# Attention inputs laid out transposed by the host, in a fused attention, rational MLP and routed-expert kernel

## The edit

The host packs q, k and v into one array `heads`: for each chunk q and k with the head's dimension on the partitions (`QT`, `KT_`), and k and v with the token on the partitions. One transfer of 1 MB brings a chunk; before it was three of 256 KB. The transposes on PE and their copies on ACT go away. The decays of q and k, two multiplications a chunk on POOL, become one on v and a table `ydecay`, by which DVE multiplies the attention's output when it moves it out of PSUM (`copy_x1`, before a copy on ACT). `mm1` takes `x1_hi` with both weights ahead of `x1_lo`, and waits for `x1_lo` only then; `mm2` likewise takes all of `g_hi` ahead of `g_lo`. The router's slots move one later. In the opening, group 0 starts with the first half of `w_in`, the rest of `w_in` and most of `w_out` are split inside group 0, and all low parts of `w_out` are DVE's.

```diff
-        router_slot = {6 * c + n: (n, c) for c in range(GC) for n in range(2)}
-        attention_slot = {6 * c + (2, 3, 5)[n]: (n, c) for c in range(GC) for n in range(3)}
+        router_slot = {6 * c + 1 + n: (n, c) for c in range(GC) for n in range(2)}
+        attention_slot = {6 * c + (3, 5, 6)[n]: (n, c) for c in range(GC) for n in range(3)}
+
+        def wout_piece_at(f):
+
+            return (f + 3) // 2 if f % 2 and (f + 3) // 2 < WCH else None
...
         def load_chunk(sp, b, c):
-            for n, t in enumerate((q, k, v)):
-                src = t[bass.ds(b, 1), :, c * P:(c + 1) * P, :].rearrange("o h s d -> s (o h) d")
-                sp.dma_start(qkv[:, n], src).then_inc(qkv_in, 16)
...
+            load_first(0, QT, first_qk_in)
             sp.dma_start(cst[:, soon], const[:, soon]).then_inc(const_in, 16)
-            load_first(0, [1])
-            sp.dma_start(rat[:, 0:4], rat_a.rearrange("(o n) -> o n", o=1).to_broadcast([P, 4])).then_inc(const_in, 16)
-            sp.dma_start(rat[:, 4:6], rat_b.rearrange("(o n) -> o n", o=1).to_broadcast([P, 2])).then_inc(const_in, 16)
-            load_first(0, [2])
-            for s in looped:
-                sp.sem_inc(s, 1)
+            load_first(0, K_, first_kv_in)
+            load_first(1, QT, first_qk_in)
+            load_first(1, K_, first_kv_in)
+            sp.dma_start(ydecay[:], const[:, CONST_COLS:CONST_COLS + YDECAY_COLS]).then_inc(ydecay_in, 16)
+            for c in range(2, GC):
+                load_first(c, QT, first_qk_in)
+                load_first(c, K_, first_kv_in)
+            for i in range(WCH // 2):
+                load_win(i)
+            sp.dma_start(rat[:, 0:4], rat_a.rearrange("(o n) -> o n", o=1).to_broadcast([P, 4])).then_inc(rat_in, 16)
+            sp.dma_start(rat[:, 4:6], rat_b.rearrange("(o n) -> o n", o=1).to_broadcast([P, 2])).then_inc(rat_in, 16)
...
+            load_wout(0)
+            load_wout(1)
+            for i in range(WCH // 2, WCH):
+                load_win(i)
+            sp.wait_ge(y_ready, opened(1))
+            load_chunk(sp, 0, GC)
             for c in range(1, GC):
-                load_first(c)
-            for i in range(WCH):
-                load_piece(i)
+                sp.wait_ge(y_ready, opened(c + 1))
+                load_wout(2 * c)
+                load_wout(2 * c + 1)
...
-            pe.wait_ge(const_in, CONST_IN)
...
-            def transposes(g, c):
-                src = source(g, c)
-                pe.wait_ge(qk_scaled, opened(at(g, 2 * GC, 2 * c + 2)))
-                if not (isinstance(g, int) and g == 0):
+            def scores(g, c):
+                if isinstance(g, int) and g == 0:
+                    pe.wait_ge(first_qk_in[c], 16)
+                else:
+                    pe.wait_ge(att_in, opened(16 * at(g - 1, GC, c + 1)))
                     pe.wait_ge(state_ready, opened(at(g, GC, c)))
                     pe.wait_ge(x1_copied, opened(at(g, GC, c)))
                 if not (isinstance(g, int) and g < 2):
                     pe.wait_ge(logit_copied, opened(at(g - 2, GC, c + 1)))
...
-            def scores(g, c):
-                qT, kT, _ = buffers_of(g, c)
-                pe.wait_ge(qkT_copied, opened(at(g, 2 * GC, 2 * c + 2)))
+                qT, kT = transposed(g, c, QT), transposed(g, c, KT_)
...
-                    pe.wait_ge(first_v_in[c], 16)
-                else:
-                    pe.wait_ge(qkv_in, opened(48 * at(g - 1, GC, c + 1)))
+                pe.wait_ge(v_scaled, opened(at(g, GC, c + 1)))
...
 
 
             def mm1(g, f):
+                opening = isinstance(g, int) and g == 0
                 if f == 0:
-                    pe.wait_ge(x1_lo_ready, opened(at(g, GC, GC)))
-                if not (isinstance(g, int) and g == 0 and f < 2):
+                    pe.wait_ge(x1_hi_ready, opened(at(g, GC, GC)))
+                if not (opening and f < 2):
                     pe.wait_ge(act_done, opened(at(g, FT, f - 1)))
-                if isinstance(g, int) and g == 0 and f == FT // 2:
-                    pe.wait_ge(win_lo_done, WCH)
+                if opening and f % (FT // 2) == 0:
+                    pe.wait_ge(win_hi_done, WCH // 2 if f == 0 else WCH)
                 fs = slice(f * P, (f + 1) * P)
-                terms = [(wt[:, kk, fs], xt[:, kk, :])
-                         for wt, xt in ((win_hi, x1_hi), (win_hi, x1_lo), (win_lo, x1_hi)) for kk in range(KT)]
-                for n, (wt, xt) in enumerate(terms):
-                    t = nc.tensor.matmul(bank_h[f % 2][:], wt, xt, start=(n == 0), stop=(n == len(terms) - 1))
+                for n, (wt, xt) in enumerate(((win_hi, x1_hi), (win_lo, x1_hi), (win_hi, x1_lo))):
+                    if n == 1 and opening and f == 0:
+                        pe.wait_ge(win_lo_pool, 2)
+                        pe.wait_ge(win_lo_dve, 2)
+                    if n == 1 and opening and f == FT // 2:
+                        pe.wait_ge(win_lo_dve, WCH - 2)
+                    if n == 2 and f == 0:
+                        pe.wait_ge(x1_lo_ready, opened(at(g, GC, GC)))
+                    for kk in range(KT):
+                        t = nc.tensor.matmul(bank_h[f % 2][:], wt[:, kk, fs], xt[:, kk, :],
+                                             start=(n == 0 and kk == 0), stop=(n == 2 and kk == KT - 1))
                 t.then_inc(h_ready, 1)
 
             def mm2(g, f):
-                pe.wait_ge(g_lo_ready, opened(at(g, FT, f + 1)))
+                pe.wait_ge(g_hi_ready, opened(at(g, FT, f + 1)))
                 if f == 0:
                     pe.wait_ge(x2_copied, opened(at(g, GC, 0)))
                 for c in range(GC):
-                    cs = slice(c * P, (c + 1) * P)
-                    for n, (gt, wt) in enumerate(((g_hi, wout_hi), (g_hi, wout_lo), (g_lo, wout_hi))):
-                        t = nc.tensor.matmul(acc[c][:], gt[:, f % 2, cs], wt[:, f, :],
-                                             start=(f == 0 and n == 0), stop=(f == FT - 1 and n == 2))
+                    for n, wt in enumerate((wout_hi, wout_lo)):
+                        nc.tensor.matmul(acc[c][:], g_hi[:, f % 2, c * P:(c + 1) * P], wt[:, f, :],
+                                         start=(f == 0 and n == 0), stop=False)
+                pe.wait_ge(g_lo_ready, opened(at(g, FT, f + 1)))
+                for c in range(GC):
+                    t = nc.tensor.matmul(acc[c][:], g_lo[:, f % 2, c * P:(c + 1) * P], wout_hi[:, f, :],
+                                         start=False, stop=(f == FT - 1))
...
-            for piece, c in ((transposes, 0), (transposes, 1), (scores, 0), (transposes, 2), (scores, 1), (output, 0),
-                             (transposes, 3), (output, 1), (scores, 2), (scores, 3), (output, 2), (output, 3)):
+            pe.wait_ge(opened_all, 1)
+            for piece, c in ((scores, 0), (scores, 1), (output, 0), (scores, 2), (output, 1), (scores, 3), (output, 2),
+                             (output, 3)):
                 piece(0, c)
-            pe.wait_ge(const_late_in, CONST_LATE_IN)
+            pe.wait_ge(x1_copied, opened(GC))
             pe.wait_ge(state_ready, opened(GC))
-            pe.wait_ge(win_lo_done, KT)
             for f in range(LAG):
                 mm1(0, f)
...
-                attention = None if last else (transposes, scores, output)
+                attention = None if last else (scores, output, nothing)
...
-                        if f // 2 < SOON:
-                            pe.wait_ge(wout_lo_soon, f // 2 + 1)
-                        else:
-                            pe.wait_ge(wout_lo_later, f // 2 - SOON + 1)
+                        pe.wait_ge(wout_lo_done, f // 2 + 1)
...
+            act.wait_ge(const_in, 16)
             place_state(0, 0)
-            copy_qkT(0, 1)
-            for c in range(GC):
-                for i in (range(0, 2), range(2, 4), range(4, 7), range(7, 9))[c]:
-                    split(i)
-                if c + 1 < GC:
-                    place_state(0, c + 1)
-                if c + 2 < GC:
-                    copy_qkT(0, c + 2)
-                copy_x1(0, c)
-                split_x1(0, [c])
-            for i in range(9, WCH + SOON):
-                split(i)
+            place_state(0, 1)
+            place_state(0, 2)
+            split_win(0)
+            split_x1(0, [0])
+            split_win(1)
+            place_state(0, 3)
+            split_x1(0, [1])
+            split_win(2)
+            split_win(3)
+            split_x1(0, [2])
+            split_x1(0, [3])
+            act.wait_ge(rat_in, RAT_IN)
+            nc.scalar.activation(abs_b1[:], rat[:, 5:6], ACT.Abs).then_inc(rat_ready, 1)
+            act.wait_ge(rat_ready, 1)
+            split_wout(0)
+            split_wout(1)
...
-                attention = None if last else (copy_qkT, place_state, copy_x1)
+                attention = None if last else (place_state, nothing, nothing)
...
-                    if first and SOON + f < WCH:
```

(152 more changed lines are left out.)

79 lines of the change are left out of this document (39 added, 40 removed).

## The program it belongs to

```python
# attention with decay: 8 heads of 64, gamma = 1 - 2 ** (-5 - head), one state of 64 x 64 a head
for t in range(S):
    state = gamma[None, :, None, None] * state + np.einsum('bhd,bhe->bhde', k[:, :, t], v[:, :, t])
    y[:, :, t] = scale * np.einsum('bhd,bhde->bhe', q[:, :, t], state)
x = np.ascontiguousarray(attn_out.transpose(0, 2, 1, 3)).reshape(B * S, H * D)
# rational MLP, w_in 512 x 2048, w_out 2048 x 512
h = x @ w_in
P = a[0] + a[1] * h + a[2] * h2 + a[3] * h3
Q = 1.0 + np.abs(b[0]) * np.abs(h) + np.abs(b[1]) * h2
x = (P / (Q + 1e-06)) @ w_out
# router and 8 experts, w1 512 x 1024, w2 1024 x 512: each token goes to its best expert
e_idx = np.argmax(x @ w_gate + modality_bias[modality_id], axis=1)
out[mask] = gate_w[mask, None] * (np.maximum(x[mask] @ w1[e], 0.0) @ w2[e])
```

## Where the time went without the edit

| | before |
|---|---|
| time, median of 3 runs | 1148.34 us (1144.86 to 1149.21) |
| the profiled execution's own time | 1141.64 us |
| span of the profiled execution | 1139.8 us |
| PE busy | 1058.2 us (93%) |
| DVE, ACT, POOL busy | 707.2, 597.9, 724.2 us |
| DMA packets; under 512 B | 103466; 81660 |
| granted clock of PE, mean | 0.974 |

### Profiler output for the unedited kernel

One profiled execution on the slowest core, in us unless ns is written; L12 is line 12 of the kernel. 1 busy time (PEld: TensorE's weight loads), 2 busy tenths in 40 slices (PEclk: granted clock), 3 DMA queues, 4 the chain that ended last, 5 costly groups with the idle time before them and its releaser, 6 DMA issues.

```text
span 1139.8 us, 19755 instructions
## 1 busy us (share of the span) xinstructions
PE 1058.2 (93%) x5925; PEld 871.9 (76%) x5926; DVE 707.2 (62%) x696; ACT 597.9 (52%) x970; POOL 724.2 (64%) x531
## 2 busy tenths in 40 slices
PE   5589999999999999999999999749999999999995
PEld 4467877887788778877887788637888888888884
DVE  2889697669776877787768777475424243345221
ACT  3577666666666665667566766604414143344121
POOL 2398998788968897789778899823334152354121
PEclk9799999999999999999999999959999999999998
DMA  9702111211021102110120000615243251550100
GB/s 240 210 1 56 29 28 40 55 28 29 37 55 28 28 37 46 37 28 37 29 54 0 37 1 1 236 43 183 104 180 105 108 183 35 181 188 29 46 27 16
DMA packets 103466, 80.67 MB, mean 71 GB/s; under 512 B 81660, under 2 KB 81916, under 8 KB 103424
## 3 DMA queue, kind: packets, MB, share of 16 engines
q1 hardware_dynamic: 95088, 61.27, 19.2%
q0 software_dynamic: 4880, 12.59, 3.3%
q10 hardware_dynamic: 3456, 6.29, 1.5%
HBM read 69.65 MB, written 13.89 MB: 73 GB/s over the span
## 4 chain that ended last, share of the span: by engine, by line
PE 82%; DVE 6%; POOL 4%; ACT 3%; issue 2%; SPq 1%; DMA 1%; ACTq 0%; DVEq 0%; POOLq 0%
PE bank L524 21%; PE bank L534 20%; PE bank L652 14%; PE bank L674 14%; PE bank L661 2%; DVE x_lo L1051 2%; PE bank L483 2%; PE bank L508 2%; PE bank L504 1%; PE bank L473 1%; PE bank L556 1%; PE bank L636 1%; POOL work L922 1%; PE bank L499 1%; POOL work L927 1%
## 5 line engine op out<-in xcount | busy, mean ns | idle before, releaser
L1059 DVE RECIPROCAL work<-work 128x256 f32<-128x256 f32 x192 | 331.1, 1737 | 77.7 <-POOL work L922 77.7
L922 POOL TENSOR_TENSOR work<-work 128x512 f32<-128x512 f32 x96 | 145.7, 1517 | 55.7 <-ACT work L756 55.6
L534 PE MATMUL bank<-wout_hi,g_hi 128*128 128x512 f32 x384 | 157.2, 409 | 4.8 <-POOL g_lo L934 2.5
L982 POOL DMA_INDIRECT out<-e_y_sb,slot_token x29 | 29.7, 1023 | 192.3 <-ACT e_y_sb L874 191.1
L534 PE MATMUL bank<-wout_lo,g_hi 128*128 128x512 f32 x384 | 151.5, 394 | 0.0
L534 PE MATMUL bank<-wout_hi,g_lo 128*128 128x512 f32 x384 | 149.9, 390 | 0.0
L927 POOL TENSOR_TENSOR work<-work 128x512 f32<-128x512 f32 x96 | 136.2, 1419 | 14.0 <-ACT work L764 13.7
L930 POOL TENSOR_TENSOR work<-work 128x512 f32<-128x512 f32 x96 | 125.7, 1309 | 7.5
L934 POOL TENSOR_TENSOR g_lo<-work,g_hi 128x512 fp32r<-128x512 f32 x96 | 129.0, 1344 | 1.3 <-ACT g_hi L771 1.3
L524 PE MATMUL bank<-x_hi,win_hi 128*128 128x512 f32 x384 | 109.4, 407 | 19.3 <-DVE x_lo L1051 19.1
L1069 DVE TENSOR_TENSOR work<-work 128x512 f32<-128x512 f32 x96 | 105.4, 1098 | 33.8 <-POOL work L930 31.2
(11 more groups left out here) (163 smaller groups left out, 1913.0 us busy)
## 6 DMA issues: line engine op xcount, KB each, us to landing
raw<-in_moe_w SPq DMA_DIRECT2D x16, 2048.0 KB, 8.6
x_scratch<-tile_rows ACTq DMA_DIRECT2D x24, 256.0 KB, 2.2
qkv<-in_q SPq DMA_DIRECT2D x20, 256.0 KB, 3.3
qkv<-in_k SPq DMA_DIRECT2D x20, 256.0 KB, 4.0
qkv<-in_v SPq DMA_DIRECT2D x20, 256.0 KB, 4.3
win_raw<-in_moe_w_in SPq DMA_DIRECT2D x8, 512.0 KB, 9.0
wout_raw<-in_moe_w_out SPq DMA_DIRECT2D x8, 512.0 KB, 7.0
first_qkv<-in_q SPq DMA_DIRECT2D x4, 256.0 KB, 4.1
```

Of the source, the lines that this page charges most:

```text
L534: t = nc.tensor.matmul(acc[c][:], gt[:, f % 2, cs], wt[:, f, :], start=(f == 0 and n == 0), stop=(f == FT - 1 and n == 2))
L922: nc.gpsimd.tensor_tensor(h_den[:, s], h_den[:, s], h_q2[:, s], ALU.add).then_inc(den_ready, 1)
L1059: nc.vector.reciprocal(den, den).then_inc(recip_done, 1)
```

## Measured

Faster: a run takes 4.6% less time than it did.

| | before | after |
|---|---|---|
| time, median of 4 runs | 1148.78 us (1144.86 to 1150.32) | 1095.14 us (1093.88 to 1096.08) |
| ratio | | 0.9537, 95% interval 0.9511 to 0.9564 |
| the profiled execution's own time | 1141.64 us | 1096.08 us |
| span of the profiled execution | 1139.8 us | 1094.3 us |

The kernel is faster by 53.6 us. Of the page of the changed kernel (busy time, PE's granted clock in 40 slices, DMA packets): PE's busy time fell by 21 us, and its share rose from 93% to 95%; there are 29815 packets in place of 103466.

The account below looks back on a forecast made before the run. The prediction took PE to bound the groups. Transposes 20.7 us, boundary waits 13.7 us and an earlier opening 15 us sum to 49 us off 1148, so 1099 us, with 1083 to 1120 us as the range.

Parts of the forecast that it names:

- PE bounds the groups, and the transposes go: Inside the groups: PE is the limit, and eight transposes a chunk at 1.03 us leave 20 chunks, 20.7 us.
- The boundary waits go: At group boundaries: PE's waits for x1's low part and the copied sums, 8.6 + 5.1 us, both go, 13.7 us.
- The first mm1 starts near 30 us, and 15 of 20 us are kept: Opening: first mm1 starts near 30 us, not 50.5 us; 15 of the 20 us remain as gain.
- DVE pays part back in group 0: After the first mm1 starts: DVE splits twelve weight pieces, before six, and multiplies four outputs, costing part of 20 us.
- DVE has room for a multiplication a chunk in the groups: In the groups: an added DVE multiplication of about 0.66 us a chunk, 10 us for 15, fits in 60 us idle.
- The sum: Whole kernel: 20.7 + 13.7 + 15 = 49 us off 1148, so 1099 us.
- the opposing forecast: Attention slots: DVE's reciprocals come late and mm2 waits, 3 us for 20 chunks, 60 us; about 1159 us; chance of slower 0.03.

## Looking back

### Why the prediction was right

The prediction was 1099 us with 1083 to 1120 us as its range, and 1095.14 us was measured. The main cause of the outcome is PE's path in groups 1 to 4: the eight transposes of a chunk and the two waits at each group boundary left it. Each of these groups fell from about 115.9 to 108.8 us, 28.4 us for the four. Put back one at a time, the transposes returned 13.9 us and the waits 9.3 us of these 28.4 us. Most of the rest is that a wait for x1's low part took 1.7 us before and only 0.7 us when put back. The second cause is the opening, which together with group 0 gave 14.9 us in the traces; which of its edits gave it was only in part tested. The packed transfers stayed in every run, so what they give alone is not shown; in neither trace does PE wait for a transfer in groups 1 to 4.

- **PE bounds the groups, and the transposes go: 20.7 us expected.** Right in kind, too large in size. With the transposes alone put back the kernel took 1109.79 us, 14.7 us more. The prediction took 1.03 us a chunk from busy time, which runs to the end of the last transpose, though the next matmul has started by then: in the kernel before, a chunk's transposes run for 1.03 us from 115.31 us, and the next `mm1` starts at 116.10 us. The distance between groups grew by 0.87 us a chunk. And the prediction counted 20 chunks at the full price, but group 0 has four of them and ended 1.8 us earlier with the transposes than without. PE kept its full clock at the group's end there; with that taken out, an estimate from one pair of traces is about 2 us for the four, as PE is not the main limit in group 0.
- **The boundary waits go: 13.7 us expected.** Right, though the parts differ. With both put back alone the kernel took 1110.31 us, 15.2 us more, and a full group 2.3 us more. The waits for the copied sums came back as they were (5.2 us over five, 5.1 us in the kernel before), four of the five for x1's low part at 0.7 us and not 1.7 us, and the fifth, at the end of group 0, at 7.6 us, where the changed kernel waits 3.7 us. In the changed kernel PE is busy for all of 250:650 us, 97.2 to 97.6% before.
- **The first mm1 starts near 30 us, and 15 of 20 us are kept.** The reasons given were that `mm1` needs only half of w_in, no transposes and no low parts ahead of it. Right by the traces: 30.43 us in place of 50.53 us, and group 0 ends at 161.88 us in place of 176.73 us, 14.9 us earlier. The attention of group 0 ended 13.6 us earlier on PE and the wait behind it fell from 10.5 to 4.0 us; that the absent transposes did the first is argued and was not tested alone. Half of w_in did nothing for the time: with all of w_in loaded and split first, the start moved to 33.85 us and the time stayed at 1094.66 us. Much of the 8.9 us of splitting x1 on DVE was POOL's doing. In the changed kernel POOL is idle then, and the four splits (x_lo) take 2.5 us. In the kernel before with POOL held back they take 2.6 us, but there, although `mm1` started 5.6 us earlier, the time did not change (ratio 0.9997): DVE's small operations for the router's bias, ahead of its first reciprocal, took 11.5 us beside POOL in place of 2.2 us. The change moves them to the end of group 0, which the prediction does not count. The start of `mm1` alone is the wrong mark: the start of DVE's first reciprocal, a step of the rational function, is the better one. From it to the end of group 0 three traces of the kernel before and its variant took 117.45, 117.09 and 117.11 us. The change moved it from 59.28 to 38.93 us, by 20.4 us, and the stretch behind it grew to 122.95 us.
- **DVE pays part back in group 0.** Right: its work there rose from 106.88 to 122.54 us, and group 0 took 5.3 us more. Taking 5.9 us of it away, with all of w_in ahead, made group 0 5.4 us shorter. But moving 8.1 us of the same kind of work to POOL did not help (131.80 us): DVE then waited 15.5 us for POOL in place of 6.0 us, so that the gain is limited by both.
- **DVE has room for a multiplication a chunk in the groups.** Right. It took 0.68 us, as estimated from the mask, and in the groups behind group 0 PE never waits for DVE. The stalls of the opposing forecast (1159 us) did not come.
- **The sum.** The traces show 14.9 + 28.4 + 2.2 + 0.1, together 45.5 us (the spans' difference), 4 us less than the 49 expected, and the medians 53.6 us. The trace of the kernel before is one of its short executions; a second one was 5.4 us longer, 3.7 us of it in group 0, where small operations of DVE ran beside POOL. The changed kernel's runs lie within 2.2 us of each other. So the prediction's nearness to the median owes something to a spread that it did not think of.

The Trainium skill, SBUF — State Buffer, section "Who interferes with whom", says that a DVE instruction with two SBUF inputs contends with a GpSimd instruction that reads SBUF, and that one with at most one SBUF input outside the 2-port modes does not. These traces agree: x_lo, with two SBUF inputs, took 2.2 us beside POOL's splits and 0.62 us without, while the reciprocal, with one, stays at 1.73 to 1.74 us on average in both kernels with POOL at work. The new `copy_x1` reads one input from PSUM and one from SBUF, and stays at 0.68 us.

### What to carry to other kernels

Put the terms of an engine-bound loop in distances between two marks of the loop, not in busy time of short overlapping matmuls: here 0.87 us against 1.03 us a chunk. In an opening, look for the instruction from which the rest takes the same time in several traces, and judge each edit by it: in one run the first `mm1` came 5.6 us earlier and in another 3.4 us later, and neither changed the time. Work that is put off into a stretch has its price set by the engine that bounds that stretch; group 0 was bound by DVE with POOL close behind, so putting split work there, or moving it from one to the other, gained nothing.

### What the runs showed of the hardware

- POOL's work can slow a short operation of DVE several times over: x_lo took 2.2 us beside POOL's splits and 0.62 us with POOL idle. Three of four operations on 192 elements a partition took 1.32 to 1.40 us beside POOL's operations of 1.3 to 1.5 us, and one took 2.51 us beside its splits of about 2.8 us, in place of 0.36 us. So an earlier start can lose time: one execution of the kernel before started `mm1` 1.9 us earlier than another, met POOL's work with those operations, and ended group 0 3.7 us later.
- A wait of PE can cost more than its length. After the 3.7 us wait at the end of group 0 the first `mm1` took 5.83 us at a granted clock of 0.5 (1.2 GHz), against 2.74 us at 2.4 GHz. In the kernel with the transposes back PE waited twice there, 1.4 and 1.6 us, and the clock stayed at the upper level.
